# Values given out over two steps with four probability buffers, GpSimd on other units, feed-forward tiles of 512

### What does this kernel compute?

```python
q_pool = q.reshape(B, H, S // 2, 2, D).mean(axis=3)          # B 4, H 8, S 1152, D 64: 576 queries per head
scores = scale * np.matmul(q_pool, k.transpose(0, 1, 3, 2))
scores = scores - np.max(scores, axis=-1, keepdims=True)
attn = np.exp(scores)
attn = attn / (np.sum(attn, axis=-1, keepdims=True) + 1e-09)
x = np.matmul(attn, v)                                       # then laid out as 2304 tokens x 512
h = x @ w_in                                                 # 512 -> 2048
y = (h * (1.0 / (1.0 + np.exp(-h)))) @ w_out                 # 2048 -> 512
a = y @ w1                                                   # 512 -> 1024
b = y @ w2
out = ((a * b) @ w3) @ w_out2                                # 1024 -> 1024 -> 512
```

### Which lines change?

In attention the second half of a unit's values goes into the step after that of the first half, except around the two changes of accumulation (u = 1 and 10), where both halves of a unit stay in one step. The probability buffers are four. The 15 blocks of maxima sit in steps 17, 0 and 2 to 14 instead of 17 and 0 to 13. GpSimd has the units with n % 3 == 0 instead of n % 3 == 2, its other work is put in another order between them, and DVE takes a block of maxima ahead of a pL instead of behind it. In the feed-forward networks a tile has 512 tokens (five tiles, the last of 256 tokens), the loops over tiles are unrolled, and gF has one buffer.

```diff
+    ITEM_STEP = {17: 0, 0: 1, **{s: s for s in range(2, ITEMS)}}
-    RING = 3
+    RING = 4
-    TILE = 384
-    TILES = TOK // TILE
+    TILE = 512
+    TILES = -(-TOK // TILE)
-            gF = [sb(f"gF{r}", [TILE], F32, st) for r in range(2)]
+            gF = sb("gF", [TILE], F32, st)
-        LO_POOL = (ALL - 1) // RING
+        LO_POOL = ALL // 3
         def by_pool(n):
-            return n % RING == RING - 1 and n != ALL - 1
+            return n % 3 == 0
+        def item_at(p, s):
+            if s < 0:
+                return item_at(p - 1, s + UNITS) if p > 0 else None
+            if p == 0 and s < 2:
+                return 1, s
+            if s not in ITEM_STEP:
+                return None
+            into = p + (2 if s == UNITS - 1 else 1)
+            return (into, ITEM_STEP[s]) if into < PAIRS else None
...
 # GpSimd
                 n = UNITS * p
+                p_lo(n)
                 if more:
                     k_lo(p + 1, 2)
                     q_lo(p + 1, 1)
                 if not first:
                     v_lo(p, 1)
-                p_lo(n + 2)
+                p_lo(n + 3)
                 v_lo(p, 2)
-                w_lo(p)
-                p_lo(n + 5)
                 if more2:
                     sum_q(p + 2)
-                p_lo(n + 8)
+                p_lo(n + 6)
+                w_lo(p)
+                p_lo(n + 9)
                 if more2:
                     q_lo(p + 2, 0)
-                p_lo(n + 11)
                 if not first:
-                    normalize(p - 1, 1, lo_done(n + 11))
+                    normalize(p - 1, 1, (qL_ready, 2 * (p + 2) + 1) if more2 else lo_done(n + 9))
+                p_lo(n + 12)
                 if more2:
                     k_lo(p + 2, 0)
                 if not first:
                     normalize(p - 1, 0, (normalized, 2 * p - 1))
-                p_lo(n + 14)
+                p_lo(n + 15)
...
 # ScalarE
-            def silu(n, r):
+            def silu(n, r, w):
                 act.wait_ge(h_ready, n + 1)
-                need(act, gL_ready, n - 1)
+                need(act, gL_ready, n)
...
 # DVE
                     n = UNITS * p + u
+                    item = item_at(p, u - 1)
+                    if u == 17 and more:
+                        place_odd(p + 1)
+                    if item is not None:
+                        take_max(*item)
+                    if u == 15 and more:
+                        reduce_max(p + 1)
                     if n > 0 and not by_pool(n - 1):
                         p_lo(n - 1)
...
-                    if u == 6:
+                    if u == 7:
                         w_hi(p)
...
-                    if u < ITEMS - 1 and more:
-                        take_max(p + 1, u + 1)
...
 # TensorE
-                    item = (p + 1, u + 1) if u < ITEMS - 1 else (p + 2, 0) if u == UNITS - 1 else None
...
+                    item = item_at(p, u)
+                    if u % NC == 1 and n > LAG:
+                        values(n - LAG - 1, 1)
                         values(n - LAG, 0)
+                        if item is not None:
+                            score_max(*item)
+                        score_t(p, u)
+                        values(n - LAG, 1)
+                        continue
+                    if u == LAG and item is not None:
+                        score_max(*item)
                     score_t(p, u)
+                    if u == NC + LAG and item is not None:
+                        score_max(*item)
...
+                    if u % NC != LAG:
+                        if n > LAG:
+                            values(n - LAG - 1, 1)
...
+                        if item is not None:
+                            score_max(*item)
+                    if n >= LAG:
+                        values(n - LAG, 0)
...
-            tile1(0, 0)
-            tile1(1, 1)
-            with pe.Fori(1, TILES // 2) as u:
-                tile1(2 * u, 0)
-                tile1(2 * u + 1, 1)
+            for t in range(TILES):
+                tile1(t, (t + 1) % 2)
```

More of the change, by code:

```diff
@@ L60, in block_kernel @@
     ITEMS = len(ITEM)
-    RING = 3
+    ITEM_STEP = {17: 0, 0: 1, **{s: s for s in range(2, ITEMS)}}
+    RING = 4
     assert NC == 9 and Q <= 1024 and KW <= 512 and ITEMS == QT * KB == 15
-    TILE = 384
-    TILES = TOK // TILE
+    TILE = 512
+    TILES = -(-TOK // TILE)
+    assert TILES % 2 == 1 and 3 <= TILES and TILE <= 512
     C1, C2 = FF // P, F2 // P
@@ L121, in block_kernel @@
         ffn = ExitStack()
-        with ExitStack() as st:
-            fstage = [sb(f"fstage{r}", [FOLDW], F32, st) for r in range(2)]
         xH, xL = [None, None], [None, None]
-        for j in range(2):
+        for j in (1, 0):
             xH[j] = sb(f"xH{j}", [KC, TILE], F32R, ffn)
             xL[j] = sb(f"xL{j}", [KC, TILE], F32R, ffn)
+            if j == 1:
+                with ExitStack() as st:
+                    fstage = [sb(f"fstage{r}", [FOLDW], F32, st) for r in range(2)]
         with ExitStack() as st:
@@ L154, in block_kernel @@
         obank = [psum[:, 6 + hd, 0:HALF] for hd in range(2)]
-        hbank = [psum[:, r, 0:TILE] for r in range(2)]
-        accbank = [psum[:, 2 + m, 0:TILE] for m in range(MC)]
-        abbank = [[psum[:, 0, 0:TILE], psum[:, 6, 0:TILE]], [psum[:, 1, 0:TILE], psum[:, 7, 0:TILE]]]
+        hbank = [psum[:, r, :] for r in range(2)]
+        accbank = [psum[:, 2 + m, :] for m in range(MC)]
+        abbank = [[psum[:, 0, :], psum[:, 6, :]], [psum[:, 1, :], psum[:, 7, :]]]
         FOLD_ORDER = [0, 6, 1, 7, 2, 3, 4, 5]
@@ L239, in block_kernel, with span, width @@
         LAG = 2
-        LO_POOL = (ALL - 1) // RING
+        def span(t):
+            return slice(t * TILE, min(TOK, (t + 1) * TILE))
+        def width(t):
+            return slice(0, min(TILE, TOK - t * TILE))
+        LO_POOL = ALL // 3
         LO_DVE = ALL - LO_POOL
         def by_pool(n):
-            return n % RING == RING - 1 and n != ALL - 1
+            return n % 3 == 0
         def lo_done(n):
-            pools = min((n + 1) // RING, LO_POOL)
+            pools = n // 3 + 1
             return (pL_pool, pools) if by_pool(n) else (pL_dve, n + 1 - pools)
+        def item_at(p, s):
[7 more added lines that the diff above has]
+            return (into, ITEM_STEP[s]) if into < PAIRS else None
         def kblock(b):
@@ L358, in _ @@
             out_v = outT.rearrange("(m p) t -> p m t", p=P)
[L359 to L363, removed]
+            for t in range(TILES):
+                sp.wait_ge(out_taken, (t + 1) * MC)
+                sp.dma_start(out_v[:, :, span(t)], oS[t % 2][:, :, width(t)]).then_inc(out_stored[t % 2], 16)
             for e in range(2):
-                sp.wait_ge(out_stored[e], 16 * (TILES // 2))
+                sp.wait_ge(out_stored[e], 16 * len(range(e, TILES, 2)))
         @block.gpsimd
@@ L478, in exp @@
                 if by_pool(n):
-                    need(act, pL_pool, n // RING - 1)
-                    act.activation(pF[n // RING % 2][:], scores, ACT.Exp, scale=SCALE).then_inc(pF_ready, 1)
+                    need(act, pL_pool, n // 3 - 1)
+                    act.activation(pF[n // 3 % 2][:], scores, ACT.Exp, scale=SCALE).then_inc(pF_ready, 1)
                 else:
@@ L552, in x_hi @@
                 for k in range(KC):
-                    act.copy(xH[e][:, k, :], xT[:, k, bass.ds(t * TILE, TILE)]).then_inc(ready, 1)
+                    act.copy(xH[e][:, k, width(t)], xT[:, k, span(t)]).then_inc(ready, 1)
             act.wait_ge(kL_ready, KB * PAIRS)
@@ L558, in _ @@
             act.wait_ge(normalized, 2 * (PAIRS - 1))
-            x_hi(0, 0, xH_ready, (h_ready, 0))
+            x_hi(0, 1, xH_ready, (h_ready, 0))
             take_o(PAIRS - 1, 1)
-            def silu(n, r):
+            def silu(n, r, w):
                 act.wait_ge(h_ready, n + 1)
-                need(act, gL_ready, n - 1)
-                act.activation(gF[r][:], hbank[r], ACT.Silu).then_inc(silu_done, 1)
+                need(act, gL_ready, n)
+                act.activation(gF[:, w], hbank[r][:, w], ACT.Silu).then_inc(silu_done, 1)
                 act.wait_ge(silu_done, n + 1)
                 need(act, g_used, n - 1)
-                act.copy(gH[r][:], gF[r][:]).then_inc(gH_ready, 1)
+                act.copy(gH[r][:, w], gF[:, w]).then_inc(gH_ready, 1)
             def take_y(t):
@@ L572, in take_y @@
                 for m in range(0, MC, 2):
-                    act.copy(xT[:, m, bass.ds(t * TILE, TILE)], accbank[m]).then_inc(y_taken, 1)
+                    act.copy(xT[:, m, span(t)], accbank[m][:, width(t)]).then_inc(y_taken, 1)
             act.wait_ge(pL_dve, LO_DVE)
@@ L592, in tile1 @@
                         act.copy(woH[:, c, :], wostage[c % 2][:]).then_inc(woH_ready, 1)
-                    silu(C1 * t + c, c % 2)
+                    silu(C1 * t + c, c % 2, width(t))
                     if c == 0 and not first:
@@ L602, in tile1 @@
```

(109 more changed lines are left out.)

20 lines of the change are left out of this document (5 added, 15 removed).

### Where does the old version spend its time?

The page is one execution under the profiler, slowest core; times in us unless marked ns, Lnnn a source line. Parts: engine busy times, 40 slices in busy tenths (PEclk is TensorE's granted clock), DMA queues, the critical chain, the costliest instruction groups (busy, mean ns, idle before and its releaser), DMA issues.

```text
span 1392.1 us, 27745 instructions
## 1 busy us (share of the span) xinstructions
PE 1319.0 (95%) x11568; PEld 1270.8 (91%) x11568; DVE 589.2 (42%) x931; ACT 610.7 (44%) x1174; POOL 341.0 (24%) x294
## 2 busy tenths in 40 slices
PE   6999999999999999988999999999999999999998
PEld 5888888888888888878999999999998999999998
DVE  6666666666666666633311111111126322222211
ACT  3666666666666666665423222222225322211211
POOL 4455555555565555441000000000000000000000
PEclk9999999999999999999999999999999999999999
DMA  3122222212211221102200000000107000000000
GB/s 130 43 69 69 69 69 69 69 38 67 68 53 53 67 69 52 35 18 62 61 1 1 1 1 0 1 2 7 39 1 257 1 23 1 23 24 0 23 23 23
DMA packets 25834, 58.65 MB, mean 42 GB/s; under 512 B 7152, under 2 KB 10352, under 8 KB 25712
## 3 DMA queue, kind: packets, MB, share of 16 engines
q1 hardware_dynamic: 25712, 56.91, 12.7%
HBM read 52.04 MB, written 4.79 MB: 41 GB/s over the span
## 4 chain that ended last, share of the span: by engine, by line
PE 75%; issue 9%; POOL 7%; ACT 5%; DVE 3%; DMA 1%; POOLq 0%; DVEq 0%; SPq 0%; ACTq 0%
PE psum L873 18%; PE psum L874 18%; PE psum L875 18%; PE psum L940 10%; PE psum L890 6%; POOL pL L401 5%; PE psum L919 4%; DVE mx L672 2%; ACT pH L477 2%; POOL vL L393 2%; PE psum L921 1%; ACT psum L482 1%; ACT tmpA L497 0%; ACT mrow L489 0%; ACT tmpB L498 0%
## 5 line engine op out<-in xcount | busy, mean ns | idle before, releaser
L672 DVE TENSOR_REDUCE mx<-psum 128x2 f32<-128x768 f32 x240 | 229.1, 958 | 155.7 <-PE psum L890 155.6
L477 ACT ACTIVATE pH<-psum 128x576 fp32r<-128x576 f32 x288 | 188.7, 655 | 212.9 <-PE psum L921 212.6
L940 PE MATMUL psum<-pH,vH 64*128 64x288 f32 x1152 | 192.8, 313 | 44.8 <-POOL pL L401 35.7
L802 DVE TENSOR_TENSOR gL<-gF,gH 128x384 fp32r<-128x384 f32 x96 | 53.6, 558 | 309.4 <-ACT gH L568 309.4
L940 PEld LDWEIGHTS psum<-pH,vH 64*128 64x128 f32 x1152 | 118.5, 184 | 69.0 <-POOL pL L401 43.7
L940 PE MATMUL psum<-pH,vL 64*128 64x288 f32 x1152 | 180.4, 291 | 0.0
L940 PE MATMUL psum<-pL,vH 64*128 64x288 f32 x1152 | 180.1, 291 | 0.0
L401 POOL TENSOR_TENSOR pL<-pF,pH 128x576 fp32r<-128x576 f32 x95 | 134.9, 1420 | 136.5 <-ACT pF L480 136.5
L706 DVE TENSOR_TENSOR pL<-psum,pH 128x576 fp32r<-128x576 f32 x193 | 144.8, 750 | 54.9 <-ACT psum L482 54.9
L565 ACT ACTIVATE gF<-psum 128x384 f32<-128x384 f32 x96 | 47.2, 492 | 267.1 <-PE psum L875 267.0
L874 PE MATMUL psum<-xL,winH 128*128 128x384 f32 x384 | 128.8, 335 | 1.6 <-issue 1.6
(11 more groups left out here) (96 smaller groups left out, 2819.1 us busy)
## 6 DMA issues: line engine op xcount, KB each, us to landing
qraw<-in_qT SPq DMA_DIRECT2D x16, 576.0 KB, 4.0
kraw<-in_kT SPq DMA_DIRECT2D x16, 576.0 KB, 3.8
vraw<-in_v SPq DMA_DIRECT2D x16, 576.0 KB, 3.7
rsums<-recips SPq DMA_DIRECT2D x32, 144.0 KB, 3.0
outT<-oS SPq DMA_DIRECT2D x6, 768.0 KB, 3.5
wstage<-in_w_in SPq DMA_DIRECT2D x16, 256.0 KB, 4.2
fstage<-in_w3T SPq DMA_DIRECT2D x8, 512.0 KB, 4.6
w12stage<-in_w SPq DMA_DIRECT2D x8, 512.0 KB, 4.6
```

Of the source, the lines that this page charges most:

```text
L477: act.activation(pH[r][:], scores, ACT.Exp, scale=SCALE).then_inc(pH_ready, 1)
L672: dve.tensor_reduce(mx[:, qt, :, kb], bank[:, :, 0:KW], AX.X, ALU.max).then_inc(max_taken, 1)
L802: dve.tensor_tensor(gL[r][:], gF[r][:], gH[r][:].bitcast(F32), ALU.subtract).then_inc(gL_ready, 1)
L940: last = pe.matmul(obank[hd], vals[own(rows_of), c, hd:hd + 2, :].rearrange("p e d -> p (e d)"), probs[own(rows_of), hd, :], start=(c == 0 ...
```

### How long did it take before?

| What | Value |
|---|---|
| profiled execution: its own time, span in the trace | 1393.86 us, 1392.1 us |
| TensorE matmul busy | 1319.0 us, 95% of the span |
| DVE, ScalarE, GpSimd busy | 589.2, 610.7, 341.0 us |
| TensorE busy from 105 to 637 us (attention) | 486.42 of 532.00 us |
| TensorE busy from 1100 to 1300 us (second feed-forward) | 200.00 of 200.00 us |
| one exponential of ScalarE, 128x576 (L477) | 655 ns |
| one block of maxima on DVE (L672) | 958 ns |
| one pL on DVE (L706), on GpSimd (L401) | 750 ns, 1420 ns |
| granted TensorE clock | 1.00 in every stretch after the first 35 us |

### What was predicted before the run?

TensorE was taken to bound attention and the feed-forward networks. From 1394.4 us, 31 us for attention's waits and the start, 9 us for fewer matmuls and 1 us at the end came off: 1353 us, range 1339 to 1376 us.

### Did it help?

Run time went down by 3.7%.

| | before | changed |
|---|---|---|
| median | 1394.6 us (1393.01 to 1394.99, 4 runs) | 1342.41 us (1341.67 to 1343.30, 4 runs) |
| ratio, 95% interval | | 0.9628 (0.9611 to 0.9645) |
| span of the profiled execution | 1392.1 us | 1339.6 us |
| start to the first transposed scores | 26.5 us | 24.6 us |
| attention (to the first matmul of the first network) | 611.4 us | 575.3 us |

The stages are cut at the first matmul of each in the two traces. Of the 52.5 us between the spans, 38.0 lie before the first network (36.1 + 1.9), 14.5 in the two networks (9.7 + 4.8). Some 1.1 of the 1.9 us at the start are a block of maxima that now stands behind the first scores instead of ahead of them, so that it is moved and not saved; the rest is no more than the start varies by among kernels that share it (24.6 to 25.4 us).

The account below looks back on a forecast made before the run.

Parts of the forecast that it names:

- TensorE sets the end, and in attention only its idle time can go: Whole kernel: TensorE bounds it; attention's work is fixed, only idle time can go, 45.6 us from 105 to 637 us.
- GpSimd's order, about one wait a pair: Attention: GpSimd works 1.29 us on a w_in slice, reaches the waiting pL late, and TensorE loses 1.33 us.
- both remedies: Attention: GpSimd's work reordered, and half of a unit's values filling steps with a late pL; together four fifths of 31.6 us.
- Four fifths of the 31.6 us: Attention: that share of TensorE's 30 waits for a pL of GpSimd, 31.6 us in all, was expected to go.
- 31 us with the smaller waits: Attention: total gain expected from the waits for GpSimd's pL, the first 105 us and the smaller waits.
- Nothing but the count of matmuls in the networks, 9 us: Feed-forward networks: only the count matters; five tiles instead of six save 672 of 4032 matmuls, 8.9 us.
- 1 us at the end: End of the kernel: the narrower last tile shortens the last copies and the store by about 1 us.
- The mis-sized term: Feed-forward networks: the gain of 9 us from fewer matmuls and 1 us from the narrower last tile.
- TensorE never waits there: Feed-forward networks: TensorE has no waits, so only the count of matmuls matters.
- The rival, DVE's low parts late behind the blocks of maxima, 1408 us: Attention: pL behind maxima costs 0.25 us in some 220 steps, 55 us come back; chance of slower by over 0.2%: 0.05.

### Why the prediction held, and where its sum was off

The kernel took 1342.4 us where 1353 us were predicted: 52 us were gained and 41 us expected, 31 in attention and 10 in the networks. Both terms were too small.

**TensorE sets the end, and in attention only its idle time can go.** Right. The main cause of the gain is that TensorE no longer waits for the low parts that GpSimd makes: 34 waits, 35.7 us, became none, and attention went from 611.4 to 575.3 us.

**That the cause is GpSimd's order, about one wait a pair, where it works on a slice of w_in ahead of the awaited low part.** Right for that wait in the kernel before: with that one line moved, and nothing else, it took 1370.0 us, 24.3 us less, 21.6 of them in attention. But a second wait in each pair, 16 times, 12.8 us in all, is not one of order: GpSimd was idle there until ScalarE's exponential released it. And in the changed kernel GpSimd's new order is hardly needed. With GpSimd's units and order put back in it, it took 1345.6 us, only 3.2 us more. TensorE's new order, which gives half of a unit's values out one step later, wants each low part about 0.9 us later, and with four probability buffers instead of three the exponentials can run ahead. The two remedies overlap. With GpSimd's units and order changed alone the kernel before took 1369.1 us, a gain of 25.0 us. With the wider tiles it took 1379.7 us; TensorE's order and the fourth buffer on top of them gained 34.1 us, and with GpSimd's part too 1379.7 - 1342.4 = 37.3 us. The prediction named both remedies and priced them as one, which was enough for the sum and would not have been for choosing between them.

**Four fifths of the 31.6 us, and 31 us with the smaller waits.** Too small, 38.0 us measured up to the first network, and this by two errors that partly cancel.

The first: idle time was taken for the whole price of a wait. The idle time of the named waits of attention fell by only 22.1 us (50.1 to 28.0). Read from start to start, beyond the pace of a group of matmuls (0.13 us, 0.18 us at 384 columns), these waits and the first group behind each took 74.8 us before (86 waits) and 41.1 us after (48 waits), near to the 36.1 us by which attention became shorter. So each wait cost some 0.28 us beside its idle time. Besides, all waits for GpSimd's low parts went, not four fifths of them, and most of those for the maxima (7.4 to 1.3 us) and for the maxima that ScalarE turns into a row (4.0 to 0.6 us).

The second: a cost that the prediction put at nothing, 23.2 us of idle time, 31 waits, for ScalarE's copies of the two accumulators. Around each change of accumulation the change puts the values ahead of the scores, so ScalarE starts that unit's two exponentials just as the accumulators are done, and the copies stand behind 1.3 us of work. With the scores put first again in these two steps the kernel took 1319.8 us, 22.7 us less. This was readable from the diff: every product that TensorE moves changes when the engine behind it is free. It was luck that the two errors had opposite signs: without the second the time would have been below the stated range of 1339 to 1376 us.

**Nothing but the count of matmuls in the networks, 9 us, and 1 us at the end.** The mis-sized term: with the feed-forward part changed alone (tiles of 512 and unrolled loops) the kernel took 14.4 us less. The count is right (672 fewer at 0.013 us; at 256 columns the measured 0.12 us fits), and so is the end: from the last matmul to the end of the span it took 5.2 us and now 4.1 us. But "TensorE never waits there" was read from a row of the second network (1100 to 1300 us) only. In the first, 4.1 us were lost where the loop over tiles turned back: pauses of 0.65 and 1.62 us, then a granted clock of 0.68 in a stretch of 4 us. Unrolled, the loop and this loss are gone. Some 1.1 of the 4.1 us are the slower clock, and two other kernels with the same loop paused there but kept a clock of 1.00 and lost 2.4 and 2.6 us. Another 0.9 us is the first low part of the first network, for which TensorE waited 1.36 us and now 0.48 us, since the wider tile covers more of the chain. The terms add up to 15.0 us for 14.5; short gaps around the narrow last tile take the rest back. The Trainium skill, Runtime: NRT & Kernel Launch, in its section on instruction fetch mechanics, says that a taken branch out of the fetched window has to fetch its target before execution goes on. The trace agrees in kind at this back jump (idle time with no producer behind it), but the loop of the second network, 576 matmuls a turn, turned back without a pause, and no run changed the loop alone: the cause of the pauses is not shown.

**The rival, DVE's low parts late behind the blocks of maxima, 1408 us.** It did not come: 15 waits, 3.5 us, all in one step of each pair.

Left open: how much of the 34.1 us is the order and how much the fourth buffer on the unchanged order, which was not run. Going back to three buffers in the changed kernel gave 1361.9 us, 19.5 us more, which is above the 1354.7 us that GpSimd's part and the tiles add up to (1394.1 - 25.0 - 14.4, from two separate runs). So with three buffers the new order as it stands, with its 23.2 us of waits for the accumulator copies, gains nothing beside GpSimd's part; with the scores first in the two steps this was not run.

### What carries over to other kernels?

When a saturated engine waits for a side engine that is only half busy, look first at what stands ahead of the awaited piece in the side engine's program: one moved line gave 24.3 us here in the kernel before, 21.6 of them in attention. If the side engine was idle before the awaited piece, as here at the second wait of each pair, its order is not what is late. Two remedies for one wait do not add up, so price them apart. And when products are shifted in the order of the saturated engine, follow each into its reader and ask what that reader starts just before something more urgent: that cost more than 22 us here, and was cured by where one call stands.

### What did the runs show of the hardware?

- Where a loop over two tiles, 768 matmuls a turn, turned back, TensorE lost 4.1 us in the trace of the kernel before and 2.4 and 2.6 us in those of two other kernels with the same loop. All three had two pauses with no producer behind them (0.65 and 1.62, 0.50 and 1.34, 0.80 and 1.19 us). Only behind the first pair of pauses was the granted clock lower, 0.68 from 908 to 912 us and 1.00 from 912 us on: seven matmuls of 384 columns started 0.32 us apart instead of 0.173, which is the lower of the two clock levels, 1.2 GHz. So a pause of this size can be paid for a second time, and need not be.
- A wait of TensorE costs more than its idle time: around the wait shown above 0.72 us were lost for 0.56 us of idle time, and the first two groups behind it start 0.21 us apart instead of 0.13 (303.16 to 303.37). Over the 86 waits of attention in the kernel before this comes to some 0.28 us a wait. Likewise, when the waits for the accumulator copies went from 23.2 to 0.8 us, the time fell by 22.7 us although new waits of 3.3 us for the maxima came in their place.
- Each matmul costs about 0.013 us beside its columns, the same at 256, 384 and 512 columns. The Trainium skill, TensorE: Matmul & The Clock Gate, in its section on the back-to-back issue gap, gives N / 2.4 + 2.5 ns for a single one, which by my estimate from it is 215.8 ns at 512 columns; here the measured 0.227 us decides.
